# Linear attention with decay, then two MLPs, on one core: another order of the first attention pass and of the first token transform

**Profiler page.** How to read it: one execution, slowest core, us unless ns; L and a number is a source line. 1 busy time by engine, 2 the same in 40 slices (tenths; PEclk the granted TensorE clock), 3 DMA queues, 4 the chain that set the end, 5 groups by cost and what they waited for, 6 DMA issues and landing times.

```text
span 424.9 us, 10448 instructions
## 1 busy us (share of the span) xinstructions
PE 395.5 (93%) x4324; PEld 374.8 (88%) x4324; DVE 262.6 (62%) x523; ACT 169.5 (40%) x349; POOL 151.0 (36%) x165
## 2 busy tenths in 40 slices
PE   1766879999999999999999999999999999999997
PEld 1755768889898899999989999999899999899996
DVE  4987769899646574456644434124796762796762
ACT  3788455676241665113341121112564220565210
POOL 2999431989602571002000206672026010026000
PEclk9999999999999999999999999999999999999999
DMA  7991237654434000000041484530000002000002
GB/s 248 416 408 58 78 150 239 236 167 135 131 140 141 1 4 2 2 2 2 2 168 57 135 365 104 156 114 2 0 2 1 2 17 95 1 0 2 0 20 93
DMA packets 13080, 41.36 MB, mean 97 GB/s; under 512 B 1512, under 2 KB 5610, under 8 KB 12266
## 3 DMA queue, kind: packets, MB, share of 16 engines
q1 hardware_dynamic: 9648, 24.16, 17.2%
q0 software_dynamic: 1008, 13.01, 7.9%
q10 hardware_dynamic: 2378, 3.54, 2.4%
HBM read 37.16 MB, written 4.72 MB: 99 GB/s over the span
## 4 chain that ended last, share of the span: by engine, by line
PE 85%; POOL 4%; issue 3%; ACT 3%; DVE 2%; DMA 2%; SPq 0%; POOLq 0%; DVEq 0%; ACTq 0%
PE PS L1338 23%; PE PS L1340 22%; PE PS L1339 22%; PE PS L1366 4%; PE PS L1422 3%; POOL R L508 3%; PE PS L1433 2%; DMA R<-r_dram 2%; PE PS L1400 1%; POOL WP L493 1%; PE PS L1539 1%; PE PS L1387 1%; PE PS L1370 1%; PE PS L1490 1%; ACT RM L683 1%
## 5 line engine op out<-in xcount | busy, mean ns | idle before, releaser
L1160 DVE SCALAR_TENSOR_TENSOR HL<-PS,HH 128x384 fp32r<-128x384 f32 x48 | 26.7, 556 | 78.1 <-ACT HH L823 78.1
L823 ACT ACTIVATE HH<-PS 128x384 fp32r<-128x384 f32 x48 | 23.6, 491 | 93.2 <-PE PS L1340 93.2
L1338 PE MATMUL PS<-W2H,HH 128*128 128x384 f32 x144 | 49.7, 345 | 0.0
L1340 PE MATMUL PS<-W2H,HL 128*128 128x384 f32 x144 | 48.2, 335 | 0.0
L1339 PE MATMUL PS<-W2L,HH 128*128 128x384 f32 x144 | 48.2, 334 | 0.0
L1338 PE MATMUL PS<-UTH,W1H 128*128 128x384 f32 x138 | 47.8, 346 | 0.4 <-DVE UTL L1125 0.4
L1340 PE MATMUL PS<-UTH,W1L 128*128 128x384 f32 x138 | 46.2, 335 | 0.0
L1339 PE MATMUL PS<-UTL,W1H 128*128 128x384 f32 x138 | 46.2, 334 | 0.0
L508 POOL TENSOR_TENSOR R<-R,WP 128x384 f32<-128x384 f32 x40 | 40.0, 1003 | 10.0 <-ACT UR L685 5.5
L973 DVE TENSOR_TENSOR KW<-KW,WP 128x384 f32<-128x384 f32 x40 | 32.9, 824 | 8.7 <-PE PS L1366 8.2
L1340 PE MATMUL PS<-SGH,ZL 128*128 128x384 f32 x96 | 32.1, 334 | 0.0
(11 more groups left out here) (164 smaller groups left out, 981.0 us busy)
## 6 DMA issues: line engine op xcount, KB each, us to landing
KW<-kw_dram SPq DMA_DIRECT2D x6, 768.0 KB, 6.2
RAW<-w_dram SPq DMA_DIRECT2D x12, 384.0 KB, 4.5
R<-r_dram SPq DMA_DIRECT2D x8, 384.0 KB, 5.9
V<-v_dram SPq DMA_DIRECT2D x8, 288.0 KB, 6.9
W1H<-w_dram POOLq DMA_DIRECT2D x1, 2304.0 KB, 9.6
W2H<-w_dram POOLq DMA_DIRECT2D x1, 2304.0 KB, 9.7
SGH<-w_sgt_dram POOLq DMA_DIRECT2D x1, 2304.0 KB, 11.7
RAW<-w_sgt_dram SPq DMA_DIRECT2D x6, 384.0 KB, 3.3
```

The costliest lines, as they stand in the source:

```text
L823: act.activation(HH[:, f % HSLOT, :], hidden_bank(n, f), ACT.Relu).then_inc(s_hh, 1)
L1160: dve.scalar_tensor_tensor(HL[:, f % HSLOT, :], hidden_bank(n, f), 0.0, HH[:, f % HSLOT, :].bitcast(F32), ALU.max, ALU.subtract).then_inc( ...
L1338: pe.matmul(dst, lh, rh, start=start, stop=False)
L1340: return pe.matmul(dst, ll, rh, start=False, stop=stop)
```

**Starting point.**

| | before |
|---|---|
| time, median of 3 runs | 430.94 us (425.92 to 432.97) |
| profiled execution, its own time | 426.95 us |
| profiled execution, span | 424.9 us |
| TensorE (PE) busy | 395.5 us, 93% |
| VectorE (DVE) busy | 262.6 us, 62% |
| ScalarE (ACT) busy | 169.5 us, 40% |
| GpSimd (POOL) busy | 151.0 us, 36% |
| share of the chain that ended last on PE | 85% |
| share of that chain on POOL | 4% |

**Reference program.**

```python
def _attn_ref(r, k, v, w, u):                # B=2, H=8, S=768, D=48
    for t in range(S):
        cur = einsum('bhd,bhe->bhde', u[None] * kt, vt)
        y[:, :, t] = einsum('bhd,bhde->bhe', rt, state + cur)
        state = wt[:, :, :, None] * state + einsum('bhd,bhe->bhde', kt, vt)
    return y

def _moe_ref(x, w_ch1, w_ch2):               # x: 2 x 768 x 384
    X = np.fft.fft(np.fft.fft(x, axis=1), axis=2)
    u = x + np.real(X)
    un = (u - mean(u)) / sqrt(var(u) + 1e-06)
    return u + relu(un @ w_ch1) @ w_ch2      # 384 -> 1536 -> 384

def _moe2_ref(x, w_in, g_ln, w_sg, b_sg, w_out):
    h = gelu(x @ w_in)                       # 384 -> 1024
    u, v = h[..., :512], h[..., 512:]
    v_n = (v - mean(v)) / sqrt(var(v) + 1e-06) * g_ln
    v_s = einsum('ts,bsd->btd', w_sg, v_n) + b_sg[None, :, None]
    return x + (u * v_s) @ w_out

reference = _moe2_ref(_moe_ref(concat_heads(_attn_ref(r, k, v, w, u))))
```

**Change tried.**

- First pass: before level 0 of pairs 0 and 1, TensorE runs 5 and 6 matmuls on zeros. For this the memset of RM is cut in three, and its parts are signalled apart. The 12 and 2 matmuls whose result was not read (`unread`), around the start of the first transform, are gone.
- Decays of levels 2 to 5 for pairs 0 and 1 are made right behind level 0 of the pair. ScalarE copies the odd ones of levels 1 to 5 to PSUM, and `update_k` reads them there from level 1 on.
- Level 0 of all pairs: only the queries times the bonus are copied (UR); the others are read in place from R by the matmul, through a buffer QU that holds both. So `update_r` of level 0 now waits for the scores of level 0 (s_first) where it waited for the copies.
- The keys of pairs 2 and 3 are prepared on VectorE, not ScalarE.
- The host orders the pairs of the first batch as 1, 2, 0, 3. The two channel groups of the middle tile (channels 128 to 255, folded from pairs 1 and 2) are folded, rounded and multiplied first, ahead of the rest.
- GpSimd's first two `low_piece` calls wait until the folds of the outer tiles are done (s_ends).

```diff
+PLACE = (1, 2, 0, 3)
...
+            QU.append(sb(f"QU{q}", [P, 2, S]))
+            UR.append(QU[q][:, 0, :])
+            R.append(QU[q][:, 1, :])
...
+        def key_decay(q, lev, n=None):
+
+            bank, at = (4 + q, 0) if lev == 1 else (6 + q, (S >> 2) - (S >> lev))
+            return PS[:, bank, at:at + (n or S >> (lev + 1))]
...
+        def wait_scores(engine, q, lev):
+
+            if lev == 0:
+                engine.wait_ge(s_first, q + 1)
+            else:
+                engine.wait_ge(s_scores, counted(q, NLEV - 1, lev - 1))
...
+        taken = ((1, 2, 0, 3), (0, 1, 2, 3))
+        parts_taken = ((1, 0, 2), (0, 1, 2))
...
                 if lev == 0:
                     pool.wait_ge(s_kw[q], 16)
-                    pool.wait_ge(s_r[q], 16)
-                    wait_prepared(pool, q)
+                    wait_scores(pool, q, 0)
...
-            for lev in range(NLEV):
+            for q in range(2):
+                update_r(q, 0)
+                for lev in range(1, NLEV - 1):
+                    decays(q, lev)
+            for lev in range(1, NLEV):
                 for q in range(2):
-                    level(q, lev)
+                    update_r(q, lev)
+                if lev == 3:
+                    for q in range(2):
+                        decays(q, NLEV - 1)
...
             pool.dma_start(W1H[:, :], w1).then_inc(s_cast_w1, 16)
+            pool.wait_ge(s_ends, 3 * NC // 2)
             low_piece(0)
             low_piece(1)
...
-                act.activation(by_parity(UR[q][:, :], 0), by_parity(queries, 0), ACT.Copy, scale=bonus).then_inc(s_ur, 1)
-                act.copy(by_parity(UR[q][:, :], 1), by_parity(queries, 1)).then_inc(s_ur, 1)
+                act.activation(by_parity(UR[q][:, :], 1), by_parity(queries, 0), ACT.Copy, scale=bonus).then_inc(s_ur, 1)
...
+            def keep_decays(q, levels):
+
+                wait_decays(act, q, max(levels) - 1)
+                n = sum(S >> (lev + 1) for lev in levels)
+                at = wbase(levels[0])
+                act.copy(key_decay(q, levels[0], n), by_parity(WP[q][:, at:at + 2 * n], 1)).then_inc(s_kd, 1)
...
+            def middle_high():
+
+                act.wait_ge(s_mid, 3)
+                act.copy(middle(XH[0]), middle(XF[0][:, :, :, :].rearrange("p g t d -> p (g t) d"))).then_inc(s_mid_h, 1)
+
+            def ends_high(g):
+
+                act.wait_ge(s_ends, 3 * (g + 1))
+                act.copy(ends(XH[0][:, 2 * g:2 * g + 2, :]), ends(XF[0][:, g, :, :])).then_inc(s_xh, 1)
...
             prepare(1)
+            for q in range(2):
+                keep_decays(q, (1,))
             for lev in range(1, NLEV):
                 for q in range(2):
                     right_blocks(q, lev)
-                if lev in (2, 4):
-                    prepare_k(1 + lev // 2)
+                if lev == 1:
+                    for q in range(2):
+                        keep_decays(q, (2, 3, 4, 5))
...
             prepare(4)
+            middle_high()
             store_y(2)
             store_y(3)
             for g in range(NC // 2):
-                fold_high(0, g)
+                ends_high(g)
...
-                right_decay = decay_of(q, lev).rearrange("p (m two) -> p m two", two=2)[:, :, 1:2]
+                if key_decays_at(q, lev):
+                    dve.wait_ge(s_kd, decays_kept(q, lev))
+                    right_decay = key_decay(q, lev).rearrange("p (m l) -> p m l", l=1)
+                else:
+                    right_decay = decay_of(q, lev).rearrange("p (m two) -> p m two", two=2)[:, :, 1:2]
...
             for lev in range(NLEV):
                 for q in range(2):
                     keep(q, lev)
+                if lev in (2, 4):
+                    prepare_keys(1 + lev // 2)
...
             for part in range(2):
                 token_pairs(0, 2, part)
+            fold_middle()
+            middle_low()
             token_pairs(2, 3, 0)
             token_pairs(2, 3, 1)
             token_pairs(3, 4, 0)
-            fold(0, 0)
+            fold_ends(0)
             token_pairs(3, 4, 1)
-            fold(0, 1)
-            fold_low(0, 0)
-            fold(0, 2)
-            fold_low(0, 1)
-            fold_low(0, 2)
+            fold_ends(1)
+            ends_low(0)
+            fold_ends(2)
+            ends_low(1)
+            ends_low(2)
...
+                        queries = slice(at.start + 1, at.stop, 2)
                         for a in range(2):
-                            last = pe.matmul(scores(q)[parts[x], a, c, :], UK[q][heads[a], at], UR[q][heads[a], at],
+                            last = pe.matmul(scores(q)[parts[x], a, c, :],
+                                             UK[q][heads[a], at],
+                                             QU[q][heads[a], :, queries].rearrange("p two m -> p m two"),
                                              start=True, stop=True)
...
-            def unread(count, bank):
+            def warm_up(lane, count):
+                zeros = RM[:, lane, 0, :, :, :].rearrange("p c a m -> p (c a m)")
                 for _ in range(count):
-                    pe.matmul(PS[:, bank, 0:IDLE], IDENT[:, :], MASK[:, 0:IDLE], start=True, stop=True)
+                    pe.matmul(PS[:, 7, 0:2 * P], zeros[:, 0:P], zeros[:, 2 * P:4 * P], start=True, stop=True)
...
                 if b == 0:
-                    pe.wait_ge(s_xeven, 1)
+                    pe.wait_ge(s_mid_h, 1)
+                    for g in taken[0][:2]:
+                        for c in range(NC):
+                            high(g, c)
+                    pe.wait_ge(s_mid_l, 1)
+                    for g in taken[0][:2]:
+                        for c in range(NC):
+                            last = low(g, c)
+                        last.then_inc(s_fa, 1)
+                    pe.wait_ge(s_x, LANES)
...
-            for lev in range(NLEV):
+            pe.wait_ge(s_rm0, 1)
+            warm_up(0, 5)
+            score(0, 0)
+            pe.wait_ge(s_rm0, 3)
+            warm_up(1, 6)
+            score(1, 0)
+            for lev in range(1, NLEV):
                 for q in range(2):
                     score(q, lev)
...
             across(2)
             across(3)
-            unread(6, 5)
```

More of the change, by code:

```diff
@@ L321, in decay_of, with key_decays_at, decays_kept, place_of @@
             return WP[q][:, wbase(lev):wbase(lev) + (S >> lev)]
+        def key_decay(q, lev, n=None):
+            bank, at = (4 + q, 0) if lev == 1 else (6 + q, (S >> 2) - (S >> lev))
+            return PS[:, bank, at:at + (n or S >> (lev + 1))]
+        def key_decays_at(q, lev):
+            return q < 2 and lev >= 1
+        def decays_kept(q, lev):
+            return q + 1 if lev == 1 else q + 3
+        def place_of(q):
+            return PLACE[q] if q < HP else q - HP
+        def bonus_of(q):
+            return UCOL[:, place_of(q):place_of(q) + 1]
         def chunk_decay(q, k):
@@ L335, in wait_decays @@
                 engine.wait_ge(s_wp_dve, q + 1)
+            elif q < 2:
+                engine.wait_ge(s_wp_pool, 4 * q + lev if lev < NLEV - 1 else 9 + q)
             else:
@@ L339, in wait_prepared @@
         def wait_prepared(engine, q):
-            if q < 2:
+            if q < LANES:
                 engine.wait_ge(s_uk_dve, 2 * q + 2)
             else:
[L344 to L349, removed]
+                engine.wait_ge(s_uk_act, 2 * (q - LANES) + 2)
+            engine.wait_ge(s_ur, q + 1)
+        def wait_scores(engine, q, lev):
[3 more added lines that the diff above has]
+                engine.wait_ge(s_scores, counted(q, NLEV - 1, lev - 1))
+        token_banks = ((2, 4, 5, 3), (0, 1, 2, 3))
+        channel_banks = ((6, 7, 4), (7, 0, 6))
         middle_bank = (5, 5)
-        transposed_banks = ((3, 4, 5), (7, 3, 7), (2, 3, 4), (0, 1, 0))
+        transposed_banks = ((3, 2, 5), (7, 3, 7), (2, 3, 4), (0, 1, 0))
         def hidden_bank(n, f):
@@ L408, in by_two, with middle, ends @@
             return ap.rearrange("p (m two) -> p m two", two=2)
+        taken = ((1, 2, 0, 3), (0, 1, 2, 3))
+        parts_taken = ((1, 0, 2), (0, 1, 2))
+        def middle(t):
+            return t[:, :, P:2 * P]
+        def ends(t):
+            return t.rearrange("p c (s n) -> p c s n", n=P)[:, :, 0:3:2, :]
         groups = ((0, 0, slice(0, P)), (1, 1, slice(P // 2, P)), (1, 0, slice(0, P // 2 + 1)), (2, 1, slice(0, P)))
@@ L650, in prepare_k @@
                 act.wait_ge(s_kw[q], 16)
-                bonus, keys = UCOL[:, q % HP:q % HP + 1], KW[q][:, 0, :]
+                bonus, keys = bonus_of(q), KW[q][:, 0, :]
                 act.copy(by_parity(UK[q][:, :], 0), by_parity(keys, 0)).then_inc(s_uk_act, 1)
@@ L737, in attend @@
                         store_y(q)
-            def fold_high(b, g):
[L740 to L745, removed]
+            def middle_high():
[4 more added lines that the diff above has]
```

(105 more changed lines are left out.)

50 lines of the change are left out of this document (25 added, 25 removed).

**After the run.** Change in run time: +0.79%.

| | before | after |
|---|---|---|
| time, median of 18 runs each, taken together | 427.16 us (425.6 to 432.97) | 431.12 us (429.07 to 433.11) |
| ratio after / before | | 1.0079, 95% interval 1.0058 to 1.010 |
| profiled execution, own time | 426.95 us | 432.09 us |
| profiled execution, span | 424.9 us | 430.1 us |
| PE busy | 395.5 us | 404.8 us |

The kernel became 0.8% slower. The median of before is 427.16 us with 18 runs; with the three runs ahead of the prediction it was 430.94 us. Runs more than 1.5% above the fastest of their kernel are left out of the ratios in this document: 4 of the 12 runs with the late pairs copied (434.2 to 437.6 us), and none of any other kernel.

The account below looks back on a forecast made before the run. Up to 30 us VectorE, ScalarE and GpSimd are busy and nothing waits mainly for TensorE; behind the transform's hole, TensorE's own work. 1 + 1.5 - 0.5 = 2 us, plus one for the median: 428.0 us, range 422.5 to 432.0.

Parts of the forecast that it names:

- GpSimd's later chain: Low pieces some 10 us later and pair 5's level 0 waiting for scores about 3 us later: 0.5 us taken back.
- Its own rival: GpSimd's late chain delays pairs 4 and 5 scores, about 1.5 us each; first MLP stands some 5 us: 434 us; no separate chance.
- the two low pieces held back: GpSimd does two low pieces some 10 us later; counted within the 0.5 us taken back.
- its gain of 1 us: First pass: GpSimd's level 0 of pair 2, at 29.98 us, about 1 us earlier, and the end of attention with it.
- what was forecast in the first levels: First pass: warming removes up to 0.6 us from a few early levels, on a loop VectorE and GpSimd mostly bound.
- the 2 us forecast: First pass: VectorE gains two pairs' keys, about 2 us, regained if PSUM-reading updates no longer compete with GpSimd.
- the 1.5 us counted: Hole around the transform's start: the middle tile can start about 1.5 us earlier; 1.5 us counted as saved.

**Why the prediction was wrong.**

The forecast was a gain: 428.0 us for a kernel taken at 430.9 us. Measured together, the kernel before has a median of 427.16 us and the kernel after 431.12 us, 0.8% slower. That 431.12 us still lies inside the range given, 422.5 to 432.0 us, is luck: three runs had put the kernel before 3.8 us too high.

**Main cause: a wait that the change puts on GpSimd for pairs 4 to 7.** Since the matmul reads half of the queries in place, GpSimd's level 0, which overwrites them, must wait until the level 0 scores of the pair are made; before, it had a copy to rely on and could run ahead. Put alone into the kernel before, without any other part of the change, that wait cost 0.82% (ratio 1.0082, interval 1.0052 to 1.0111), as much as the whole change (1.0079). Its path is:

1. Level 0 of pair 5 starts at 82.0 us with the wait alone (81.3 us with the whole change) where it started at 76.5 us.
2. GpSimd has hardly any idle time from there up to 105 us, so its later levels and low pieces come late. (A low piece is GpSimd's subtraction that makes the low part of a piece of the MLP's weights, about 1.8 us each.) ScalarE's copies for levels 4 and 5 wait for GpSimd, and TensorE waits 1.3 us before their scores with the wait alone and 1.8 us with the whole change. Two low pieces now run beside a key update of VectorE, which takes 1.67 us instead of 0.58 us, and TensorE waits 1.3 us for the pick behind it, before a score of level 2. Before, TensorE waited 0.7 us for picks and nothing for GpSimd's levels.
3. The same wait for pair 7 holds ScalarE, which works in order, so that it rounds the tokens of the next chunk late, and TensorE stands 1.7 us at the chunk's start instead of 0.4 us.

The stretch in which this happens, from the channel transform to the end of the first MLP's first token chunk, took 69.2 us before, 74.2 us after, and 72.8 us with the wait alone.

**The step that failed** is the term for GpSimd's later chain. The forecast named the wait and the later low pieces and took 0.5 us for both together. The wait alone measured 3.6 us in the stretch, the whole change 5.0 us. The forecast saw that the queue had little idle time, and then still sized it by one delay instead of following that delay through each level to the score that needs it. Its own rival, that the late chain stalls the first MLP for some 5 us, is in substance what happened, but the sum left it out. The forecast also did not look at pair 7, where the wait reaches TensorE through ScalarE's queue.

**A term put at nothing: the matmuls that read in place.** The 48 matmuls of a pair's level 0 scores took 1.23 us where they read the queries in place and 0.93 us where they read a copy, before the change as well as in the kernel after with the late pairs copied again. That is 0.3 us of TensorE for each pair, 0.9 us for the three pairs in the stretch; with the 4.1 us of added waits it makes up the 5.0 us lost there. So the near equality of 1.0082 and 1.0079 is partly chance: the whole change has further costs, and gains that pay for them.

**The second change on GpSimd, the two low pieces held back,** was taken as two pieces some 10 us later, with no collision. It put GpSimd about 2 us behind at 75 us. Alone in the kernel before it cost 0.3% (ratio 1.0031, interval 1.0004 to 1.0058). It is entangled with the first: the kernel after with the wait removed had a ratio of 1.0061, with the pieces moved back 1.0099, with both 1.001. Moved back alone, GpSimd only stood longer at the wait. With the wait removed alone, two further low pieces ran at 85.1 us on top of a key update, which took 3.80 us instead of 1.37 us. The Trainium skill says in "SBUF — State Buffer", section "SBUF: two separate sides", that a VectorE operation with two SBUF inputs and a GpSimd operation that reads SBUF lock each other out for a whole instruction. That update has two SBUF inputs; it began at 86.2 us under the first of the two low pieces and ended at 90.0 us, behind the second (88.7 us) and the GpSimd query update after it (89.6 us). That agrees in that the one waited for the other, here through three GpSimd instructions in a row.

**First pass: its gain of 1 us is not shown.** The forecast wanted GpSimd's level 0 of pair 2 about 1 us earlier, and the end of attention with it. That level began at 29.95 us for 29.98 us, since it now waits for scores (1.76 us), and a key update at 51.5 us was 0.1 us earlier. Warming did what was forecast in the first levels, 0.92 us for 1.55 us, but the clock then fell to 0.50 from about 18 to 24 us, while in before the 24 matmuls took 0.92 us from 21.5 us on; without the warming matmuls the ratio was 1.010, at the upper end of the interval of the kernel after (1.0058 to 1.010). Keys whose decays are read from PSUM took 0.55 us each for 0.80 us on average, which saved VectorE 2.5 us; the key preparation that it took over cost 2.9 us for the 2 us forecast. The chain of states of pairs 2 and 3 began at 56.6 us for 58.4 us, but it began at 56.3 us too in the profiled execution of the kernel before with only the low pieces held back, an edit that acts after 59 us. So this 1.8 us is not shown to be a gain of the change: it goes with a stand of TensorE of 1.5 us ahead of 56.6 us, which the profile of before has; that of after has one of 1.7 us later, ahead of 58.9 us.

**A term that was missing: the granted clock.** In the profiled execution after, TensorE's clock fell to 0.50, the 1.2 GHz level, at about 59 us, at the end of 1.7 us in which it stood, and rose at 65.5 us. The state chain had ended 1.8 us earlier than before, and attention still ended 1.1 us later. Such stretches come without the warming matmuls too, and also in the kernel before, where the execution with only the low pieces held back had 0.60 and 0.55 from 60 to 64 us. The mean clock was 0.9902 in the 18 runs after and 0.9956 in 23 runs of before, which were not beside them. The clock is not the main cause: the wait alone cost 0.8% at an equal mean clock of 0.994. At a clock of 0.995 or more the span was 428.0 us after (6 runs), and before 424.6 us (19 of those 23 runs) and 425.0 us on another chip (12 runs), so 3.0 to 3.4 of the 4 us are there without such stretches.

**The transform started early, as forecast, and its gain was lost.** Its first matmul came at 65.6 us for 67.0 us. But the held-back low pieces ran beside the last low parts, which took 2.95 us for two where they took 1.46 us without them, and the next step, the channel transform, began at 76.5 us for 76.4 us. From the last copy of attention to that step the kernel took 10.9 us for 11.9 us: 1.0 us saved of the 1.5 us counted, and the later end of attention (1.1 us) took that back. With the low pieces early and the queries of the late pairs copied, the channel transform began at 74.6 us.

**Left open:** what makes the clock fall in some runs and not in others, and whether it falls more often because of the change. And with the wait and the held-back pieces both undone the kernel was not faster than before (ratio 1.001), though its profiled execution reached the first chunk's end 1.4 us earlier; its mean clock of 0.9865 may be the reason, but no run shows that.

**What to carry to other kernels.**

When a copy is dropped and data are read in place, the saved copy is small (0.5 us here on an engine with room) and what comes with it is not: whoever overwrites the data now waits for the reader, and the reads themselves can be slower (0.3 us of the limiting engine for each pair here). Follow that wait through every in-order queue behind it, in every phase that uses the same helper, not only in the phase for which the change was made. And before judging two delays on one queue apart, undo them together as well: each of the two hid the gain of the other. Last, a mark that moved in one profiled execution is no gain until a run without the change has been looked at for the same mark.

**What the runs showed of the hardware beside this.**

- A key update on VectorE with its second input in PSUM took 0.54 to 0.56 us in the first pass after the change, with GpSimd busy for 7.3 to 8.7 us of each 10; with both inputs in SBUF the same update took 0.55 to 1.65 us in the first pass of the kernel before, and 3.80 us beside two low pieces in the kernel after with the late pairs copied.
- In the kernel before, 24 matmuls of a level took 1.55 us at 13.8 us with a granted clock of 1.00 in the record of that stretch, and 0.92 us after 21 us, also at 1.00. Early in this execution the duration of a known group told more of the clock than that column did.
- In two cases a half-speed stretch of several us began with or soon after a stand of TensorE: 1.71 us at 59 us in the kernel after, and 2.73 us ahead of 91 us in the kernel after with the late pairs copied. A stand of this kind does not settle it: in the profiled execution of before TensorE stood 1.49 us ahead of 56.6 us, and the clock stayed at 1.00. And the same code of the kernel before had 1.00 from 46 to 50 us in one execution and 0.61 in another.
- The 48 matmuls of 64x64 with fp32 inputs that make a pair's level 0 scores took 0.93 us with the queries in a copy of their own and 1.23 us with the same queries read in place, every second one of both halves of one buffer, at a granted clock of 1.00 each time.
